# First expert tile completed by 0/1 products, expert 0's second weights read into retired buffers, packed expert output rows, first layer in two phases

**Profile.** How to read it: one execution, slowest core, us unless ns; L and a number is a source line. 1 busy time by engine, 2 the same in 40 slices (tenths; PEclk the granted TensorE clock), 3 DMA queues, 4 the chain that set the end, 5 groups by cost and what they waited for, 6 DMA issues and landing times.

```text
span 427.6 us, 9669 instructions
## 1 busy us (share of the span) xinstructions
PE 407.4 (95%) x3284; PEld 360.9 (84%) x3285; DVE 250.9 (59%) x492; ACT 229.8 (54%) x505; POOL 77.8 (18%) x99
## 2 busy tenths in 40 slices
PE   6998996999999999999999999799999999999996
PEld 5887874898989899998989898699887789988885
DVE  1676778678564746464646465346877541686650
ACT  4866674255555546463636364234766463476543
POOL 1012112011010101010000001620398300035330
PEclk9999999899999999999999999999999999999999
DMA  8968699699777777776766941732200030220003
GB/s 275 357 199 274 216 360 328 230 322 337 228 276 230 267 238 269 252 258 241 255 227 242 318 170 32 210 100 74 75 2 1 3 124 25 74 74 0 0 0 147
DMA packets 32522, 78.15 MB, mean 183 GB/s; under 512 B 3881, under 2 KB 4009, under 8 KB 32497
## 3 DMA queue, kind: packets, MB, share of 16 engines
q1 hardware_dynamic: 25953, 59.40, 40.9%
q0 software_dynamic: 4080, 14.16, 9.9%
q10 hardware_dynamic: 2464, 4.27, 2.7%
HBM read 56.29 MB, written 18.38 MB: 175 GB/s over the span
## 4 chain that ended last, share of the span: by engine, by line
PE 82%; DVE 6%; DMA 3%; ACT 3%; issue 2%; SPq 2%; another core or an unknown queue 1%; POOL 0%; DVEq 0%; ACTq 0%
PE bank L1344 7%; PE bank L1343 7%; PE bank L1342 7%; PE bank L1327 7%; PE bank L1329 7%; PE bank L1328 7%; PE bank L1454 5%; PE bank L1437 4%; PE bank L1417 3%; PE bank L1390 3%; PE bank L1389 3%; PE bank L1391 3%; PE bank L1421 2%; PE bank L1281 2%; PE bank L1304 2%
## 5 line engine op out<-in xcount | busy, mean ns | idle before, releaser
L1327 PE MATMUL bank<-xh,w1h 128*128 128x240 f32 x256 | 70.2, 274 | 0.5 <-DVE xl L973 0.5
L1329 PE MATMUL bank<-xh,w1l 128*128 128x240 f32 x256 | 70.1, 274 | 0.0
L1328 PE MATMUL bank<-xl,w1h 128*128 128x240 f32 x256 | 70.1, 274 | 0.0
L967 DVE TENSOR_TENSOR w2l<-raw,w2h 128x1024 fp32r<-128x1024 f32 x32 | 37.1, 1220 | 42.7 <-ACT w2h L645 42.7
L645 ACT ACTIVATE w2h<-raw 128x1024 fp32r<-128x1024 f32 x32 | 31.6, 1050 | 48.9 <-PE bank L1344 45.2
L1342 PE MATMUL bank<-w2h,hh 128*128 128x512 f32 x128 | 50.5, 394 | 0.0
L1344 PE MATMUL bank<-w2h,hl 128*128 128x512 f32 x128 | 49.9, 390 | 0.0
L1343 PE MATMUL bank<-w2l,hh 128*128 128x512 f32 x128 | 49.9, 390 | 0.0
L560 POOL TENSOR_SCALAR att<-att,stat,mixw 128x128 f32<-128x128 f32 (+5 forms) x48 | 34.2, 719 | 85.4 <-DVE stat L1135 85.4
L1327 PEld LDWEIGHTS bank<-xh,w1h 128*128 128x128 f32 x256 | 48.6, 190 | 1.2 <-DVE xl L973 0.9
L1328 PEld LDWEIGHTS bank<-xl,w1h 128*128 128x128 f32 x256 | 48.6, 190 | 0.3
(11 more groups left out here) (172 smaller groups left out, 877.3 us busy)
## 6 DMA issues: line engine op xcount, KB each, us to landing
raw<-in_w SPq DMA_DIRECT2D x64, 512.0 KB, 5.6
xr<-tokens_by_expert POOLq DMA_DIRECT2D x8, 512.0 KB, 4.0
tokens_by_expert<-zero POOLq DMA_DIRECT2D x7, 512.0 KB, 5.3
outputs_by_expert<-zero SPq DMA_DIRECT2D x7, 480.0 KB
kt_in<-in_kT SPq DMA_DIRECT2D x12, 256.0 KB
q_in<-in_qT SPq DMA_DIRECT2D x12, 256.0 KB
out<-osb SPq DMA_DIRECT2D x12, 256.0 KB, 2.0
v_in<-in_vR SPq DMA_DIRECT2D x11, 256.0 KB, 4.1
```

Of the source, the lines that this page charges most:

```text
L967: dve.tensor_tensor(part(low), raw[:, q, :], part(high).bitcast(F32), ALU.subtract).then_inc(w_lo, 1)
L1327: pe.matmul(to, w1h[:, dc, at], xh[:, dc, 0:TILE], start=(dc == 0), stop=False)
L1328: pe.matmul(to, w1h[:, dc, at], xl[:, dc, 0:TILE], start=False, stop=False)
L1329: last = pe.matmul(to, w1l[:, dc, at], xh[:, dc, 0:TILE], start=False, stop=(dc == DC - 1))
```

**Old kernel.**

| what | value |
|---|---|
| median of 3 runs | 426.19 us (424.33 to 427.05) |
| the profiled execution: its own time, its span | 429.15 us, 427.6 us |
| busy over the span: TensorE, VectorE, ScalarE, GpSimd | 95%, 59%, 54%, 18% |
| TensorE on the chain that ended last | 82% of the span |
| layer 1 begins its last block of products | 61.8 us |
| first product of layer 2 | 86.4 us |
| first product of its second weights, tile 0 | 98.3 us |

**Computes.**

```python
# 1. decayed linear attention: q, k, v are (2, 8, 768, 64)
for t in range(S):
    state = gamma * state + k[t] (outer) v[t]
    y[t] = scale * q[t] @ state
# 2. routed experts: x is (2, 768, 512), E = 8, F = 1024
logits = x @ w_gate; local_gate = sigmoid(x @ w_local)
for b, s:                                   # in order of s
    fresh_e = argmax(logits[b, s])
    e = fresh_e if s == 0 or local_gate[b, s] < 0.5 else prev_e
    prev_e = e
    h = max(x[b, s] @ w1[e], 0)             # w1[e] 512 x 1024
    out[b, s] = softmax(logits[b, s])[e] * (h @ w2[e])   # w2[e] 1024 x 512
# 3. four causal attention experts of head size 64, top 2 of 4 mixed by softmax
```

**Modification.**

- The first tile is loaded once the first eight of twelve blocks have been scattered. TensorE transposes it into PSUM banks 0 and 1 and then adds the rows of the last four blocks there: for each block and each of four column parts one float32 product of xrow with a 0/1 matrix (hot) that puts a token at its place in the tile. GpSimd makes two of the four matrices, VectorE two. These 16 products replace the 20 dummy products around the last scans (BUSY and both keep_clock(2)); the two dummy products behind them stay. GpSimd's scatter of the last four blocks waits until the first tile is loaded.
- ScalarE splits expert 0's first weights during and just after the last blocks, the second ones before and after the tile. Expert 0's second weights go into buffers of layer 1 that are no longer in use (raw2), and expert 1's first weights are loaded earlier.
- Output rows are packed: a tile is stored at the expert's first row among all 1536, from a table of rows computed on VectorE; two tiles of rows are cleared where seven were. A store waits for the stores of the tile before.
- In the first layer of every tile all products with w1h come first (64), then those with w1l (32), so the wait for the low weights stands between the two. VectorE makes the tile's low part after the first quarter of w1l. The sums of the hidden layer end in the last third of the tile's first layer.

```diff
...
-BUSY = 16
...
-CLEARED = MAX_TILES - E + 1
+YROWS = B * S + TILE
+CLEARED = 2
 FIRST_PADS = 2
+HOT = 4
...
+    small[:, C_SLOT:C_SLOT + TILE] = np.arange(TILE)[None, :] + 1
...
+        assert retired + 4 * 4 * F <= place[0]
+        raw2 = nc.alloc_sbuf_tensor_at("raw2", [P, 4, F], F32, offset=retired)
...
+            sp.dma_start(slots[:, :], small[:, C_SLOT:C_N]).then_inc(slots_in, 16)
+
+            for j in range(NB - HOT):
+                sp.wait_ge(scattered[j], 16)
             sp.dma_start(xr[:, :, :], rows(xs, 0, TW).rearrange("(a p) n -> p a n", p=P)).then_inc(first_tile_in, 16)
+            sp.wait_ge(scores_done, NB)
+            sp.wait_ge(kv_done, states_before(NB))
+            sp.wait_ge(v_ready, NB)
+            for q in range(4):
+                sp.wait_ge(raw_in[q], 16)
+                load_w2(0, q, True)
+            for j in range(NB - HOT, NB):
+                sp.wait_ge(scattered[j], 16)
             sp.wait_ge(pads_ready, 1)
             for e in range(FIRST_PADS):
                 r = sp.value_load(pad_i[0:1, e:e + 1], min_val=0, max_val=E * REGION - TW)
                 sp.dma_start(rows(xs, r, TW).rearrange("(p a) n -> p (a n)", p=P), zero[:, :]).then_inc(first_padded, 16)
-            with sp.Fori(0, E - 1) as e:
+            for g in range(CLEARED):
+                sp.dma_start(rows(ys, YROWS - (g + 1) * TILE, TILE).rearrange("(p a) n -> p (a n)", p=TILE // 2), zero[0:TILE // 2, :]).then_inc(ys_cleared, 16)
+            for q in range(4):
+                sp.wait_ge(w_lo, q + 1)
+                sp.wait_ge(raw_in[q], 32)
+                load_w1(1, q)
+            with sp.Fori(1, E - 1) as e:
...
+                if a == NB - HOT:
+                    pool.wait_ge(slots_in, 16)
+                    pool.wait_ge(places_read, g + 1)
+                    for j in range(a, z):
+                        pool.tensor_scalar(hot[:, j - a, :], slots[:, :], places[:, j, 0:1], None,
+                                           ALU.is_equal).then_inc(hot_early, 1)
+                    pool.wait_ge(first_tile_in, 16)
...
+            for j in range(NB):
+                pool.wait_ge(scattered[j], 16)
...
+                if i == NB - 2:
+                    hi(0, 0, w1h, 0)
                 if i % C < C - 1:
                     decay_state(i)
+            hi(0, 1, w1h, 0)
+            hi(0, 2, w1h, 0)
             kept(len(GROUPS) - 2)
             token_rows(NB - 1)
             kept(len(GROUPS) - 1)
-
-
-            def hi(e, q, into, second):
-                act.wait_ge(raw_in[q], 32 * e + 16 * second + 16)
-                dst = into[:, 2 * q:2 * q + 2, :].rearrange("p a n -> p (a n)") if second else into[:, q, :]
-                act.activation(dst, raw[:, q, :], ACT.Copy).then_inc(w_hi, 1)
-
-            for q in range(4):
-                hi(0, q, w1h, 0)
-            def tile_hi(g):
+            hi(0, 3, w1h, 0)
...
-                    act.activation(xh[:, 2 * j:2 * j + 2, :].rearrange("p a n -> p (a n)"), bank[:, 4 + j, :],
+                    act.activation(xh[:, 2 * j:2 * j + 2, :].rearrange("p a n -> p (a n)"), bank[:, turned + j, :],
...
-                    act.wait_ge(ey_stored[th], 16 * n)
+                    for before in range(th, TH):
+                        act.wait_ge(ey_stored[before], 16 * n)
...
+                    row = nc.s_assert_within(first + th * P, 0, YROWS - live,
...
+            def store_row(at):
+                return act.value_load(store_i[0:1, bass.ds(at, 1)], min_val=0, max_val=B * S)
+
+            hi(0, 0, w2h, 1, raw2)
+            hi(0, 1, w2h, 1, raw2)
+            tile_hi(0, 0)
+            hi(0, 2, w2h, 1, raw2)
+            hi(0, 3, w2h, 1, raw2)
...
-                act.wait_ge(ey_done, TH * tb + 1)
-                for q in range(4):
-                    hi(e, q, w2h, 1)
+                if not first:
+                    act.wait_ge(ey_done, TH * tb + 1)
+                    for q in range(4):
+                        hi(e, q, w2h, 1)
...
-            with act.Fori(0, E - 1) as e:
+            expert(0, True)
+            for q in range(4):
+                hi(1, q, w1h, 0)
+            with act.Fori(1, E - 1) as e:
...
+            def hot_rows(j, place):
+                dve.tensor_scalar(hot[:, j - (NB - HOT), :], slots[:, :], place, None, ALU.is_equal).then_inc(hot_late, 1)
+
             def read_places(g):
                 a, z = GROUPS[g]
                 at = bank[:, 7, HP * HD:HP * HD + (z - a) * (E + 1)].rearrange("p (j n) -> p j n", n=E + 1)
                 dve.wait_ge(places_done, g + 1)
+                if z == NB:
+                    hot_rows(a, at[:, 0, 0:1])
                 dve.tensor_scalar(posi[:, a:z], at[:, :, 0], -1.0, None, ALU.add).then_inc(pos_ready, 1)
...
+            dve.wait_ge(slots_in, 16)
+            dve.wait_ge(places_read, last)
+            hot_rows(NB - 2, places[:, NB - 2, 0:1])
             read_places(last)
...
+            link(dve.tensor_tensor_scan(begin[:, :], ones[0:1, 0:E], count_row[:, 0:E], 0.0, ALU.mult, ALU.add))
+            link(dve.tensor_tensor(begin[:, :], begin[:, :], count_row[:, 0:E], ALU.subtract))
+            dve.tensor_tensor(over[:, 0:E], begin[:, :], cst[0:1, C_ROWB:C_ROWB + E], ALU.subtract).then_inc(delta_ready, 1)
+
...
-                dve.tensor_tensor(part(low), raw[:, q, :], part(high).bitcast(F32), ALU.subtract).then_inc(w_lo, 1)
...
+            def rows_link(ins, n):
+                ins.then_inc(rows_step, 1)
+                dve.wait_ge(rows_step, n)
+
+            by_store = store_f[:, :].rearrange("o (e j) -> o e j", j=MAXT)
+            rows_link(dve.tensor_scalar(last_row[:, :], route_f[:, R_NT:R_NT + E], -1.0, float(TILE), ALU.add, ALU.mult), 1)
+            rows_link(dve.scalar_tensor_tensor(by_store[:, 0:E, :], cst[0:1, C_THR:C_THR + E * MAXT].rearrange(by_tile, e=E),
+                                               -2.0 * TILE, begin[:, :].unsqueeze(2).to_broadcast([1, E, MAXT]),
+                                               ALU.add, ALU.add), 2)
+            rows_link(dve.memset(store_f[:, 0:1], 0.0), 3)
+            rows_link(dve.tensor_tensor(by_store[:, 1:E + 1, 0], last_row[:, :], begin[:, :], ALU.add), 4)
+            dve.tensor_copy(store_i[:, :], store_f[:, 0:E * MAXT + 1]).then_inc(rows_ready, 1)
+
+            lo(0, 0, w1h, w1l, 0)
+            tile_lo(0, 0)
+            for q in range(1, 4):
+                lo(0, q, w1h, w1l, 0)
+            dve.wait_ge(ey_done, 1)
+            dve.tensor_copy(delta[:, :], bank[:, 7, 0:E]).then_inc(ey_ready, 1)
+            dve.wait_ge(ey_ready, 1)
+            def expert(e, source=raw):
+                tb = dve.value_load(r_col(R_TB + e), min_val=0, max_val=MAX_TILES - 1)
+                nt = dve.value_load(r_col(R_NT + e), min_val=1, max_val=MAXT)
+                for q in range(4):
+                    lo(e, q, w2h, w2l, 1, source)
+                with dve.Fori(0, nt) as j:
+                    g = dve.snap(tb + j)
...
-                    pe.matmul(bank[:, 0, 0:2 * P], ident, cst[:, 0:2 * P], start=True, stop=True)
+                    pe.matmul(bank[:, 2, 0:2 * P], ident, cst[:, 0:2 * P], start=True, stop=True)
 
             last_g = len(GROUPS) - 1
+            def first_turned(dc):
+                return bank[:, dc // 2, dc % 2 * TW:(dc % 2 + 1) * TW]
+
+            def turn_first_rows():
+                pe.wait_ge(first_tile_in, 16)
+                for dc in range(DC):
+                    for th in range(TH):
+                        pe.matmul(first_turned(dc)[:, th * P:(th + 1) * P], xr[:, th, dc * P:(dc + 1) * P], ident,
+                                  start=(dc % 2 == 0 and th == 0), stop=False, is_transpose=True, skip_group_check=True)
+
+            def add_hot(j, dcs):
+                k = j - (NB - HOT)
+                pe.wait_ge(xrow_ready, j + 1)
+                if k < 2:
+                    pe.wait_ge(hot_early, k + 1)
+                else:
+                    pe.wait_ge(hot_late, k - 1)
+                for dc in dcs:
+                    last = pe.matmul(first_turned(dc)[:, 0:TILE], xrow[:, j, dc * P:(dc + 1) * P], hot[:, k, :],
+                                     start=False, stop=(j == NB - 1), skip_group_check=True)
+                    if j == NB - 1 and dc % 2:
+                        last.then_inc(tileT_done, 1)
+
             turn_fresh(last_g - 1)
             turn_places(last_g - 2)
             rows_and_gates(NB - 1)
-            keep_clock(2)
+            turn_first_rows()
+            add_hot(NB - 4, (0,))
             turn_fresh(last_g)
             turn_places(last_g - 1)
-            keep_clock(2)
+            add_hot(NB - 4, (1, 2, 3))
+            add_hot(NB - 3, (0,))
             turn_places(last_g)
             ends = (GROUPS[last_g][1] - GROUPS[last_g][0]) * P
             pe.wait_ge(seq_counted, 1)
@@ -1305,9 +1406,9 @@
                                                 xr[:, th, dc * P:(dc + 1) * P], ident)
```

(103 more changed lines are left out.)

14 lines of the change are left out of this document (6 added, 8 removed).

**Effect.** The kernel now needs 0.6% less time.

The changed kernel takes 423.29 us (median of 20, 421.38 to 426.33) against 425.10 us for the kernel before (median of 20): a ratio of 0.994, 95% interval 0.9918 to 0.9963, which is 2.5 us (1.8 us by the medians). The profiled execution took 422.10 us with a span of 420.6 us.

A forecast was written before the change was run, and what follows sets the result against it. It took a scatter-and-reload chain between the layers, then TensorE to the end of layer 2, as the bound. Moving the first product from 86.37 to about 82.9 us saves 3.5 us, giving 422.7 us, range 420.4 to 425.8.

The forecast's parts named there:

- the early start: Between the layers: the first product of layer 2 moves from 86.37 to about 82.9 us, 3.5 us less.
- TensorE is the limit from the first product on: First product to end of layer 2: TensorE keeps 96 products per tile and limits, so only starting earlier brings time.
- the earlier weights lie off the path: Weight loads moved forward: claimed to lie off the limiting path and bring nothing more.
- The work put among the last scans: Transposes and five 0/1 products among the last scans: claimed to delay the counts by some 0.5 us.
- the case of full clock: Eleven remaining 0/1 products on TensorE from 75.5 us: 4.5 us, ending at about 80.0.
- one with the half clock of the kernel before: The same eleven 0/1 products if the clock fall repeats: 6.2 us, ending at about 81.7.
- VectorE's chain: VectorE's work before the first product, the second limit: tile ready at 82.5 us at the earliest, 83.3 with the clock fall.
- The way to the other side: Early load some 2 us late behind weights, last scans slip, half clock: first product 87.9, time 427.7 us; no separate chance.
- The packed rows and the fewer clears: Output rows and their clearing: claimed to lie off the path and bring nothing more.

**Why the prediction was right in time, and which step of it missed.**

The prediction said 422.7 us with a range of 420.4 to 425.8; measured were 423.29 us. By ratio the gain is 2.5 us (0.994 of 425.1, interval 1.6 to 3.5), where it expected 3.5. Two errors of opposite sign stand behind this: the early start brought more than forecast, and more than half of it was given back at a place that the prediction had called free. That the time came so near is in part luck: the forecast started from 426.19 us, the median of three runs of the kernel before, and twenty gave 425.10. From there a gain of 3.5 us would have been 421.6 us, and the measured time lies 1.7 us above that.

**Main cause of the outcome.** The 0/1 products let the first tile be built before the last rows have passed through HBM, and the two phases let TensorE begin on it before the low parts of the weights are made: from the moment when the rows of blocks 8 and 9 are known, the first product of layer 2 comes after 12.76 us instead of 17.13, 4.4 us sooner. TensorE then waits 2.66 us at the end of the first tile's first layer for the second tile, whose load took 9.4 us because expert 1's weights, also moved forward, were in flight with it. With these weights held until that tile had landed, the load took 5.0 us, the wait was gone, and the kernel took 420.09 us (0.9908 of the kernel before). The early start needs both parts. With the 0/1 products taken out and the dummies back, the kernel took 425.54 us, level with the kernel before. With the first layer in one phase again and the 0/1 products kept, it took 425.76 us (1.0036 of the kernel before): TensorE then waited 4.19 us for the low parts of the weights before the first product.

**That TensorE is the limit from the first product on, so that only an earlier start counts.** This holds for tiles two to eight (22.5 us from one tile's transposes to the next in both kernels) and failed for the first. Moving the first product forward shortens the time that the second tile's load has. That load was requested 0.7 us after the first product in the kernel before (86.37 and 87.06) and 4.2 us after it in the changed one (78.45 and 82.64), since it hangs on the last scatter and the padding rows, which stayed where they were. Transposes are due 11 us after the first product: 0.7 + 7.3 in the kernel before is in time, 4.2 + 9.4 is too late by 2.6 us, 4.2 + 5.0 is not. By an estimate from these numbers, the load of the kernel before (7.3 us) would still have been 0.5 us late after the earlier start.

**That the earlier weights lie off the path.** This is the step that missed. No engine needs expert 1's weights by then, but their 2 MB went out from 79.97 us on and shared the transfer engines with a 512 KB tile that TensorE does need; the engines were 80 to 98% busy from 80 to 88 us. The Trainium skill, DMA: Bandwidth & Descriptors, section on queues, rings and completion order, says that each transfer engine takes turns between the queues it has work for, packet by packet. The trace agrees as far as it goes, since it shows times and no turns: the tile, alone on GpSimd's queue at first, still took 9.4 us beside four weight transfers on SyncE's, and 5.0 us without them.

**The size of the early start.** It was put at 3.5 us and measured 4.4. The early tile cost TensorE at most 0.2 us in the two traces of the changed kernel, transposed 1.1 us after the rows of blocks 8 and 9. The work put among the last scans delayed the last scatter by 0.7 us, where 0.5 was expected. Eleven 0/1 products took 4.72 us, near the case of full clock (4.5); the forecast had taken the middle between this case and one with the half clock of the kernel before (0.67 and 0.50 from 74 to 78 us). That the change keeps the clock up, because TensorE has work where it stood idle between scans, is not shown: with 12 dummies instead of 16 and the same code up to there, the dummies of the kernel before ran at full clock as well. VectorE's chain was then the last to end, 12.7 us after those rows, where the prediction had 13.3.

**The way to the other side, that the early tile lands late and holds the last scans.** It was not what happened in the changed kernel's traces, though in the first of them the tile landed with nothing to spare. It is real: in the kernel with one phase, which differs only behind that point, block 7's scatter and the tile's load took 8.7 us together instead of at most 7.0, TensorE waited 1.65 us, its clock fell to 0.50, and the next rows were known 2.7 us later than usual.

**Why the gain varies.** In a second execution of the changed kernel, which took 428.35 us, the wait for the second tile was 4.97 us and TensorE's clock fell to 0.50 behind it, so the next tile took another 2.8 us. The load took 9.4 us as before; it was requested 2.35 us later, counted from the first product, because the last scatter took 4.66 us instead of 2.83 and the padding rows 4.42 instead of 3.90. Of the 20 executions nine had a mean granted clock of 0.999 or 1.0 and a median of 422.1 us, eleven one of 0.991 to 0.996 and a median of 424.3 us. With the weights held, six of seven executions stood at 0.999 or more, and the median of these six is 420.0 us. That the wait for the second tile lies behind all eleven is likely and not shown; one trace shows it. The Trainium skill, TensorE: Matmul & The Clock Gate, Part 1, says that activity releases the throttle and its lack brings it back. The traces agree in part: the clock fell to 0.50 after waits of 4.97, 4.19 and 2.23 us and after two of 1.65 us, but it stayed at 1.00 after the one of 2.66 us in the first trace of the changed kernel. So the length of a wait alone does not say whether the clock falls.

**Small terms.** The packed rows and the fewer clears were not measured alone. Together with the two phases and the moved weights they showed no clear cost or gain: with the 0/1 products out, the ratio was 1.001 (0.9979 to 1.0042). Expert 0's second weights in retired buffers may take out a wait that a second trace of the kernel before shows (0.6 us in tile 0) and its first does not; no run shows this alone.

**What to carry to other kernels.**

When a chain at a stage's start is shortened, look at once at the next thing that the stage waits for: its transfer does not move with the start, and it loses as much slack as was gained. Traffic that no engine waits for is not off the path while a needed transfer is in flight; here holding 2 MB of early weights for 7 us made 423.3 us into 420.1. When a change has several parts, take each out once: here the 0/1 products and the two phases each bring nothing without the other. And a wait of TensorE can cost twice, once for its length and once for the clock behind it: 4.97 us of waiting cost 7.8 us in one trace, 2.66 us cost no more than themselves in another.

**What was not expected of the hardware.**

- A 512 KB load took 9.4 us in both traces of the changed kernel while 2 MB of weights on another queue were in flight, 5.0 us when they were held, 7.3 and 7.1 us for the second tile of the kernel before, and 3.6 and 3.5 us for its first.
- The time from the start of a scatter of 128 rows until the request that waited for it varied: 2.8 us and 4.6 us for block 7 in kernels with the same code up to there, the 4.6 us at a DMA share of only 0.21 (62 to 66 us), so traffic does not explain it. The last scatter of the changed kernel took 2.83 us in one trace and 4.66 us in the other. What sets this time is open, and through the second tile's request it sets how long TensorE waits.
- Four dummies fewer in the kernel before gave transposes 1.0 us earlier, counted from the last scatter, and a first product only 0.3 us earlier: the 2.23 us that TensorE then waited were followed by a clock of 0.50.
- The clock can differ between executions of the same code: with TensorE busy for 1.48 of 2 us ahead of them in both, the first dummies ran at 0.50 in one trace and at 1.00 in another.
